# Attention and two MLPs on one core: sizes in one transfer, near distances first, keys from ScalarE, late low parts of g on GpSimd

### What is the reference?

```python
keep = is_global | is_local
dist = np.where(is_global & ~is_local, float(n_local), np.abs(rel))
scores = np.where(keep, scores - slopes * dist, -1e9)
a = np.exp(scores - max); a = a / (sum(a) + 1e-9)
x = a @ v                                       # 1536 x 512
h = x @ w_in;  x = np.maximum(0.01 * h, h) @ w_out
h = x @ w_in2
g = (a0 + a1*h + a2*h**2 + a3*h**3) / (1 + |b0|*|h| + |b1|*h**2 + 1e-6)
out = g @ w_out2
```

### Which lines change?

- The two sizes are one array and one transfer, as are the coefficients a and b. SyncE issues the queries, ScalarE the first two tiles of keys, ahead of and behind its table load.
- Distances are computed for 128 columns ahead of the branch, and for the other 256 behind the scores of pair 0. `NEAR_DONE` takes the place of `DISTANCES_DONE` in GpSimd's wait.
- GpSimd makes the first tables 0 and 1, then scales pair 0; tables 2 and 3 follow pairs 0 and 1, and the splits of the first two input weights stand behind the scaling of pairs 2 to 5.
- For steps 92, 93 and 94 of 96, g is written in `num` and its low part is taken by GpSimd. The last two output weights are split into parts of `xT_hi` and `xT_lo` that are no longer in use, without a wait.
- The second of the last four output tiles is copied by VectorE, the others by ScalarE.

```diff
+    LATE = 2 * STEPS - 4
+        def late(n):
+            return LATE <= n < 2 * STEPS - 1
+        def out_weights(n):
+            if n < 2 * STEPS - 2:
+                return wo_hi[:, n % 2], wo_lo[:, n % 2]
+            return xT_hi[:, n % 2, 0:512], xT_lo[:, n % 2, 0:512]
...
-            sp.dma_start(counts[:, 0:2], n_global.bitcast(I32).partition_broadcast(P)).then_inc(small_in, 16)
-            sp.dma_start(counts[:, 2:4], n_local.bitcast(I32).partition_broadcast(P)).then_inc(small_in, 16)
-
-            load_queries_and_keys(0)
+            sp.dma_start(counts[:], sizes.bitcast(I32).partition_broadcast(P)).then_inc(small_in, 16)
+
+            load_queries(0)
             load_values(0)
+            load_queries(1)
+            load_values(1)
             load_weights_in(0, 0)
-            load_queries_and_keys(1)
-            load_values(1)
...
+            def late_low_g(n):
+                pool.wait_ge(g_hi_done, n + 1)
+                pool.tensor_tensor(g_lo[:, n % GRING], num[:, n % 3], g_hi[:, n % GRING].bitcast(F32),
+                                   ALU.subtract).then_inc(late_g_lo, 1)
...
                 if 0 <= n - LAG + 1 < 2 * STEPS:
                     split_w_out(n - LAG + 1)
+                if late(n - LAG):
+                    late_low_g(n - LAG)
...
-                pool.wait_ge(setup, DISTANCES_DONE)
-                for hp in range(KD):
-                    make_first_tables(hp)
-                    if hp == 0:
-                        high_w_in(0)
-                low_w_in(0)
+                pool.wait_ge(setup, NEAR_DONE)
+                make_first_tables(0)
+                make_first_tables(1)
                 for s in range(AHEAD + 4):
                     if s < AHEAD:
                         scale_p(s)
-                    if s == 1:
-                        high_w_in(1)
-                    if s == 2:
-                        low_w_in(1)
+                    if s < 2:
+                        make_first_tables(s + 2)
+                    if s in (2, 4):
+                        high_w_in(s // 2 - 1)
+                    if s in (3, 5):
+                        low_w_in(s // 2 - 1)
                     if s >= 4:
                         split_early_x(s - 4)
...
+            load_keys(0)
             act.preload_act_table_set("natural_log_exp_and_others")
+            load_keys(1)
...
             def low_g(n):
                 src = h_bank(n) if n < STEPS else work(n)
+                if late(n):
+                    return
...
+            def distances_within(c):
+                rel, key = tmp[0].bitcast(I32)[:, c], tmp[1].bitcast(I32)[:, c]
+                within, beyond, others = tmp[2][:, c], tmp[3][:, c], tmp[4][:, c]
+                dve.tensor_scalar(beyond, rel, count[:, 1:2], BIG, ALU.is_ge, ALU.mult).then_inc(setup, 1)
+                dve.tensor_scalar(others, key, count[:, 0:1], BIG, ALU.is_ge, ALU.mult).then_inc(setup, 1)
+                chain[0] += 2
+                dve.wait_ge(setup, chain[0])
+                link(dve.tensor_tensor(beyond, rel, beyond, ALU.max))
+                dve.scalar_tensor_tensor(within, others, count[:, 1:2], beyond, ALU.max, ALU.min).then_inc(setup, 1)
+                chain[0] += 1
...
+            distances_within(slice(0, P))
...
                     if s < AHEAD:
                         negated_scores(s)
+                    if s == 0:
+                        distances_within(slice(P, 3 * P))
```

More of the change, by code:

```diff
@@ L20, with attention_mlp_mlp @@
 BIG = float(2 ** 38)
-def attention_mlp_mlp(nc, q, k, v, n_global, n_local, w_in1, w_out1, w_in2, w_out2, a, b, out):
+def attention_mlp_mlp(nc, q, k, v, sizes, w_in1, w_out1, w_in2, w_out2, coefficients, out):
     B, KD, _, S = q.shape
@@ L41, in attention_mlp_mlp @@
     COUNTS_DONE = 4
-    DISTANCES_DONE = COUNTS_DONE + 4
+    NEAR_DONE = COUNTS_DONE + 4
+    DISTANCES_DONE = NEAR_DONE + 4
+    LATE = 2 * STEPS - 4
     EARLY_WEIGHTS = 7
@@ L213, in attention_mlp_mlp @@
         g_lo_done = sem("g_lo_done")
+        late_g_lo = sem("late_g_lo")
         s2_done = sem("s2_done")
@@ L227, in attention_mlp_mlp, with low_g_signal @@
         out_copied = sem("out_copied")
+        second_out_copied = sem("second_out_copied")
         out_sent = [sem(f"out_sent{i}") for i in range(4)]
+        def late(n):
+            return LATE <= n < 2 * STEPS - 1
+        def low_g_signal(n):
+            if late(n):
+                return late_g_lo, n - LATE + 1
+            return g_lo_done, n + 1 if n < LATE else LATE + 1
+        def out_weights(n):
+            if n < 2 * STEPS - 2:
+                return wo_hi[:, n % 2], wo_lo[:, n % 2]
+            return xT_hi[:, n % 2, 0:512], xT_lo[:, n % 2, 0:512]
         G = {n: sem("g_" + n) for n in (
@@ L261, in _, with load_queries @@
         def _(sp):
+            def load_queries(i):
+                b_, t = tile_of(i)
+                sp.dma_start(q_in[:, i % 2], q[b_].rearrange("g p s -> p g s")[:, :, P * t:P * t + P]
+                             ).then_inc(qk_in[i % 2], 16)
             def load_queries_and_keys(i):
                 b_, t = tile_of(i)
[L264 to L267, removed]
+                sp.wait_ge(s_ready, 2 * KD * (i - 1))
+                load_queries(i)
                 for c0, k0, n in key_window(t):
@@ L324, in load_weights @@
                 load_weights_out(mlp, f)
-            sp.dma_start(counts[:, 0:2], n_global.bitcast(I32).partition_broadcast(P)).then_inc(small_in, 16)
-            sp.dma_start(counts[:, 2:4], n_local.bitcast(I32).partition_broadcast(P)).then_inc(small_in, 16)
-            load_queries_and_keys(0)
+            sp.dma_start(counts[:], sizes.bitcast(I32).partition_broadcast(P)).then_inc(small_in, 16)
+            load_queries(0)
             load_values(0)
+            load_queries(1)
+            load_values(1)
             load_weights_in(0, 0)
-            load_queries_and_keys(1)
-            load_values(1)
-            sp.dma_start(rat_a, a.partition_broadcast(P)).then_inc(coef_in, 16)
-            sp.dma_start(rat_b, b.partition_broadcast(P)).then_inc(coef_in, 16)
+            sp.dma_start(coef[:, 0:6], coefficients.partition_broadcast(P)).then_inc(coef_in, 16)
             load_weights_in(0, 1)
@@ L368, in _ @@
                 sp.wait_ge(iota_done, 8)
-                sp.wait_ge(setup, DISTANCES_DONE)
+                sp.wait_ge(setup, NEAR_DONE)
                 load_weights_out(0, 0)
@@ L393, in _ @@
             for r in range(T // P):
-                sp.wait_ge(out_copied, r + 1)
+                if r == T // P - 3:
+                    sp.wait_ge(second_out_copied, 1)
+                else:
+                    sp.wait_ge(out_copied, r + 1 if r < T // P - 3 else r)
                 sp.dma_start(out[r * P:(r + 1) * P, :], out_sb[:, r % 4]).then_inc(out_sent[r % 4], 16)
@@ L458, in split_w_out @@
                 pool.wait_ge(w_out_s[f], 16 * (n // STEPS + 1))
-                if n >= 2:
+                if 2 <= n < 2 * STEPS - 2:
                     pool.wait_ge(s2_done, n - 1)
                 src = w_raw[:, f, 512:1024]
-                pool.tensor_scalar(wo_hi[:, n % 2], src, 1.0, 1.0, ALU.mult, ALU.mult).then_inc(wo_hi_done, 1)
+                hi, lo = out_weights(n)
+                pool.tensor_scalar(hi, src, 1.0, 1.0, ALU.mult, ALU.mult).then_inc(wo_hi_done, 1)
                 pool.wait_ge(wo_hi_done, n + 1)
-                pool.tensor_tensor(wo_lo[:, n % 2], src, wo_hi[:, n % 2].bitcast(F32),
-                                   ALU.subtract).then_inc(wo_lo_done, 1)
+                pool.tensor_tensor(lo, src, hi.bitcast(F32), ALU.subtract).then_inc(wo_lo_done, 1)
+            def late_low_g(n):
+                pool.wait_ge(g_hi_done, n + 1)
+                pool.tensor_tensor(g_lo[:, n % GRING], num[:, n % 3], g_hi[:, n % GRING].bitcast(F32),
+                                   ALU.subtract).then_inc(late_g_lo, 1)
             def scale_p(j):
@@ L656, in product_out @@
                 tb, f = divmod(m, NF)
-                g, w = n % GRING, n % 2
+                g = n % GRING
                 if n == 0 and part == 0:
@@ L661, in product_out @@
                     pe.wait_ge(wo_lo_done, n + 1)
-                    pe.wait_ge(g_lo_done, n + 1)
+                    pe.wait_ge(*low_g_signal(n))
+                high, low = out_weights(n)
                 for c in (2 * part, 2 * part + 1):
@@ L673, in product_out @@
                     if mlp == 0:
-                        ops = [(wo_hi[:, w, sl], g_hi[:, g]), (wo_hi[:, w, sl], g_lo[:, g]),
-                               (wo_lo[:, w, sl], g_hi[:, g])]
-                    else:
-                        ops = [(g_hi[:, g, sl], wo_hi[:, w]), (g_hi[:, g, sl], wo_lo[:, w]),
-                               (g_lo[:, g, sl], wo_hi[:, w])]
+                        ops = [(high[:, sl], g_hi[:, g]), (high[:, sl], g_lo[:, g]), (low[:, sl], g_hi[:, g])]
+                    else:
```

(52 more changed lines are left out.)

### What does the profiler show before the change?

How to read it: one execution, slowest core, us unless ns; L and a number is a source line. 1 busy time by engine, 2 the same in 40 slices (tenths; PEclk the granted TensorE clock), 3 DMA queues, 4 the chain that set the end, 5 groups by cost and what they waited for, 6 DMA issues and landing times.

```text
span 639.8 us, 9408 instructions
## 1 busy us (share of the span) xinstructions
PE 614.1 (96%) x2900; PEld 501.7 (78%) x2900; DVE 439.0 (69%) x966; ACT 363.6 (57%) x809; POOL 460.7 (72%) x598
## 2 busy tenths in 40 slices
PE   2898899999999999999999999999999999999996
PEld 1556688888878888888888888888888888888884
DVE  4673477667687776734222269888888888888885
ACT  3774355555566555623222267666676666866664
POOL 5675878888877888777766676777666767776652
PEclk9999799999999999999999999999999999999999
DMA  7765054741212121003333310000010000100001
GB/s 164 198 169 161 7 138 127 215 140 34 66 34 80 38 66 34 18 5 98 99 99 99 99 33 1 1 1 0 2 67 0 2 0 2 67 1 1 1 1 66
DMA packets 63575, 38.95 MB, mean 61 GB/s; under 512 B 8736, under 2 KB 57888, under 8 KB 63520
## 3 DMA queue, kind: packets, MB, share of 16 engines
q1 hardware_dynamic: 63520, 38.29, 20.8%
HBM read 34.08 MB, written 3.15 MB: 58 GB/s over the span
## 4 chain that ended last, share of the span: by engine, by line
PE 91%; DVE 4%; POOL 3%; issue 1%; ACT 1%; DMA 1%; SPq 0%; DVEq 0%; POOLq 0%
PE ps L649 41%; PE ps L680 39%; PE ps L580 3%; PE ps L564 2%; PE ps L592 2%; POOL arena L473 1%; PE ps L547 1%; PE ps L607 1%; PE ps L605 1%; PE ps L606 1%; DVE arena L1021 1%; DMA counts<-in_n_local_dram 1%; POOL wi_lo L453 0%; POOL arena L487 0%; DVE g_lo L1087 0%
## 5 line engine op out<-in xcount | busy, mean ns | idle before, releaser
L649 PE MATMUL ps<-xT_hi,wi_hi 128*128 128x512 f32 x384 | 151.0, 393 | 4.6 <-POOL wi_lo L453 3.1
L649 PE MATMUL ps<-xT_hi,wi_lo 128*128 128x512 f32 x384 | 153.4, 399 | 0.0
L649 PE MATMUL ps<-xT_lo,wi_hi 128*128 128x512 f32 x384 | 151.4, 394 | 0.0
L464 POOL TENSOR_TENSOR wo_lo<-w_raw,wo_hi 128x512 fp32r<-128x512 f32 x96 | 125.0, 1302 | 8.0
L453 POOL TENSOR_TENSOR wi_lo<-w_raw,wi_hi 128x512 fp32r<-128x512 f32 x96 | 124.3, 1295 | 7.9
L462 POOL TENSOR_SCALAR wo_hi<-w_raw 128x512 fp32r<-128x512 f32 x96 | 60.8, 633 | 52.9 <-PE ps L680 52.9
L448 POOL TENSOR_SCALAR wi_hi<-w_raw 128x512 fp32r<-128x512 f32 x96 | 59.6, 621 | 46.3 <-PE ps L649 44.2
L875 ACT ACTIVATE g_hi<-ps 128x512 fp32r<-128x512 f32 x96 | 57.8, 602 | 54.3 <-DVE ps L1081 46.4
L1087 DVE TENSOR_TENSOR g_lo<-ps,g_hi 128x512 fp32r<-128x512 f32 x96 | 66.0, 687 | 33.0 <-ACT g_hi L875 32.6
L649 PEld LDWEIGHTS ps<-xT_hi,wi_hi 128*128 128x128 f32 x384 | 72.7, 189 | 20.0 <-POOL wi_lo L453 3.5
L649 PEld LDWEIGHTS ps<-xT_lo,wi_hi 128*128 128x128 f32 x384 | 72.7, 189 | 14.3
(11 more groups left out here) (81 smaller groups left out, 1134.2 us busy)
## 6 DMA issues: line engine op xcount, KB each, us to landing
w_raw<-in_moe_w_in_dram SPq DMA_DIRECT2D x32, 256.0 KB, 2.9
w_raw<-in_moe_w_out_dram SPq DMA_DIRECT2D x32, 256.0 KB, 3.2
arena<-in_k_dram SPq DMA_DIRECT2D x60, 64.0 KB, 2.4
arena<-in_q_dram SPq DMA_DIRECT2D x56, 64.0 KB, 2.3
arena<-in_v_dram SPq DMA_DIRECT2D x12, 256.0 KB, 3.8
out_dram<-arena SPq DMA_DIRECT2D x12, 256.0 KB, 2.1
arena<-in_v_dram SPq DMA_DIRECT2D x10, 192.0 KB, 3.1
arena<-in_k_dram SPq DMA_DIRECT2D x4, 448.0 KB, 5.4
```

The source lines that it names most:

```text
L464: pool.tensor_tensor(wo_lo[:, n % 2], src, wo_hi[:, n % 2].bitcast(F32), ALU.subtract).then_inc(wo_lo_done, 1)
L649: mm = pe.matmul(dst, ws[:, n % 2, w], xs[:, kd, tok], start=i == 0, stop=i == 3 * KD - 1)
```

### How long did it take before?

| | us |
|---|---|
| median of 3 runs | 643.18 |
| the profiled execution | 641.62 |
| its span | 639.8 |
| TensorE (PE) busy | 614.1 (96%) |
| GpSimd (POOL) busy | 460.7 (72%) |
| VectorE (DVE) busy | 439.0 (69%) |
| ScalarE (ACT) busy | 363.6 (57%) |
| PE's share of the chain that ended last | 91% |

### What was expected?

TensorE was taken to carry 91% of the chain, leaving gains only in the first and last 20 us. 643.2 - 1.35 (end) - 0.9 (start) gave 641.0 us, 8 times in 10 between 638.9 and 643.1.

### Faster or slower?

About level: a run takes 0.45% less time than it did.

| | before | after |
|---|---|---|
| median, us | 642.93 (641.73 to 643.46, 6 runs) | 639.96 (638.56 to 640.33, 6 runs) |
| ratio, with its 95% interval | | 0.9955 (0.9942 to 0.9969) |
| the profiled execution, its span | 641.62, 639.8 | 640.33, 638.4 |
| PE / POOL busy | 614.1 / 460.7 | 614.7 / 463.4 |

The change takes 2.97 us off the medians, but only 1.3 us off the two profiled executions. So one of the two traces isn't like the run that the median stands for. Of 53 timed executions of the kernel before, in this and the later comparisons, 13 lie between 641.07 and 641.98 us, 40 between 642.72 and 644.07 us, and none in between. The trace of before (641.62 us) is of the quick kind.

A forecast was written before the change was run, and what follows sets the result against it.

The forecast's parts named there:

- the end: Last 20 us: low parts of g for steps 93 and 94 go from VectorE to idle GpSimd, 1.35 us gained.
- the start: First 20 us: of about 3 us saved there most will not reach TensorE, 0.9 us gained.
- ScalarE's logarithm and exponential of step 95: Near the kernel's end: they end just in time once the low parts of g are on GpSimd.
- GpSimd's low parts are ready when TensorE comes to them: At the end, steps 93 and 94: about 1.3 us each on GpSimd, ready in time as output weights are split earlier.
- The copy of one output tile by VectorE gains nothing: At the very end: no gain, because the last copy waits for the last matmul.
- the first scaling of pair 0: At the start: no longer waits for a weight split of 1.27 us, may start near 10 us instead of 13.11.
- the sizes: At the start: one transfer instead of two may bring both sizes some 1.7 us sooner.
- the near distances: At the start: distances over 128 instead of 384 columns save about 0.9 us more.
- the way to end slower: Moved splits delay pairs 5 and 6, half clock before the first MLP lasts longer: 645.5 us; slower has chance 0.07.

The follow-up runs named there:

- the start alone: The changed kernel with its late part undone, so only the start is new against the kernel before: 641.66 us, ratio 0.9978.

### Why was the prediction right or wrong?

The kernel was measured at 639.96 us, 2.97 us under before; 641.0 us, 2.2 us under 643.2, had been predicted. The direction was right, and the range of 638.9 to 643.1 us held the time. Two sizes were wrong, and in part they cancel: the end gave more than predicted, by a gain in clock that the prediction had no term for, and the start gave less.

**The main cause.** The change shortens the end of the kernel twice. First the path: from the start of the product in of step 94 to the start of the last product out it is 16.00 us before and 14.80 us after. Second the clock: before, TensorE waits 1.9 us ahead of its last product, and behind that wait the granted clock can fall to half. In an execution of 643.24 us it fell, and the last twelve matmuls took 4.33 us; in one of 641.62 us it didn't, and they took 3.00 us; after the change, where the wait is 0.56 us, they took 2.98 us. With the wait of the kernel before filled by matmuls that nobody reads, and nothing of the change in it, the kernel took 641.96 us beside 643.11 us, with the last product starting as late as before: 1.15 us (0.1 to 1.5 by the interval), from the clock alone. None of its ten executions was above 642.5 us, where 40 of 53 of the kernel before are; that these 40 are the ones with the half clock at the end is worked out from this, as only two executions of before were profiled. With only the late part of the change (low parts of g on GpSimd, the last output weights split without a wait, one output tile copied by VectorE) it took 640.34 us beside 643.25 us.

Between an ordinary execution of before (643.24 us, span 641.4) and the profiled one of after (span 638.4) the 3.0 us add up as follows: 0.33 us at the product in of step 94 (617.68 and 617.35 us), 1.19 us of path behind it, 1.35 us of the last product itself (4.33 and 2.98 us), and 0.13 us behind the last matmul.

**The end (1.35 us predicted).** This is the step that failed most, in size. The prediction moved the low parts of g of the last steps but one from VectorE, whose chain ended last, to GpSimd. Those of two steps do leave that chain (0.60 and 0.69 us before), GpSimd does them in 1.31 us each, and the next steps move up: measured 1.20 us of path. ScalarE's logarithm and exponential of step 95 end at 628.35 us, and VectorE takes the result up at 628.38 us: just in time, as predicted. The prediction took the last product at full clock, as the trace of before shows it, and so left out the 1.15 to 1.35 us of clock. The trace was of one of the quick executions (13 of 53), and in it that half clock didn't occur.

**GpSimd's low parts are ready when TensorE comes to them: right but for 0.2 us.** GpSimd's low part of step 94 runs from 627.15 to 628.46 us, and TensorE's product starts at 628.60 us, 0.18 us later than before. It costs nothing, as the last product still waits 0.56 us for its own low part.

**The copy of one output tile by VectorE gains nothing: right.** ScalarE copies the last tile at 635.15 us, 0.02 us behind the last matmul, as before.

**The start (0.9 us predicted).** This term was too large. The single steps that lead up to the first scaling of pair 0 were about right. VectorE has the sizes at 4.17 us and not at 5.36 us, 1.2 us sooner where 1.7 was predicted; the near distances take 1.1 us and not 1.9; the first scaling starts at 10.31 us where "near 10" was said. Most of it doesn't reach TensorE, as said: from 20.2 to 25.5 us the chain is GpSimd's, with 0.59 and 1.24 us of weight split between scalings. The third product in starts at 66.73 us, at 67.31 us in an ordinary execution of before, so 0.6 us is left there, and 0.33 us at 617 us. Other pairs of traces that differ in the start alone agree at the product in of step 94: 0.27 us with the late part in both kernels (617.62 and 617.35 us), 0.16 us with the late part in neither (617.33 and 617.17 us), 0.38 us where matmuls that nobody reads kept TensorE busy ahead of the third product in (616.38 and 616.00 us). So 0.2 to 0.4 us was gained where 0.9 was counted. The medians give 0.4 us on top of the late part (640.34 and 639.96 us, with ranges that overlap), but 1.6 us for the start alone. The two changes alone add up to 4.5 us where together they gave 2.97. A likely reason is that with the new start alone fewer executions have the half clock at the end, a gain that the late part makes anyway: six of ten took 641.03 to 641.75 us, where one in four of before is quick, and in the profiled one the last twelve matmuls took 3.02 us. That isn't shown.

**The half clock at 66 us (the way to end slower).** The prediction's way to end slower was that the moved weight splits delay later scalings by more than the start gains, and that the stretch at half clock behind TensorE's wait near 65 us grows. Neither came: the third product in starts no later than in an ordinary execution of before, and the stretch lasted 3.4 us after the change, 6.8 and 3.4 us in two traces of before. With TensorE kept busy ahead of that product the kernel before took 641.02 us and the changed one 638.88 us, and the product in of step 94 started 1.30 and 1.35 us sooner than in traces with a stretch of 3.4 us; that is what such a stretch costs, before and after. A longer one is hidden in part: in the trace of before with 6.8 us the third product in and the product out behind it took 1.15 us more than in the one with 3.4 us, and from the start of the former to step 94 the difference is only 0.41 us. The timeline of the changed kernel, 72.5 to 75.5 us, VectorE's rows and then GpSimd's:

```profile
72.63 0.77 DVE L1076 TENSOR_TENSOR k_stack<-arena,k_stack 64x256 fp32r<-64x256 f32 x1 [4.14 <-ACT k_stack L836]
73.32 1.51 DVE L1079 TENSOR_TENSOR k_stack<-arena,k_stack 64x256 fp32r<-64x256 f32 x1
74.86 0.70 DVE L1127 SCALAR_TENSOR_TENSOR ps<-ps,arena 128x512 f32<-128x512 f32 x1
```

```profile
73.21 1.34 POOL L477 TENSOR_TENSOR wi_lo<-w_raw,wi_hi 128x512 fp32r<-128x512 f32 x1
```

VectorE's low part of the keys (L1079) takes 0.42 us at 79.45 us in the same trace, and 1.51 us here, from 73.32 us until shortly after GpSimd's subtraction is done at 74.55 us. GpSimd works through its weight splits one after another from 64.7 us on, whatever TensorE's clock is, so VectorE comes to its next step at nearly the same time (74.86 us, and 74.96 us in the first trace of before, whose half clock lasted 3.4 us longer), and TensorE waits for its results. The page "SBUF — State Buffer" of the Trainium skill, section "SBUF: two separate sides", says that a VectorE operation with two inputs in SBUF and a GpSimd operation that reads SBUF exclude each other for a whole instruction; both kinds are met here, and by that rule, the trace agrees: 1.51 us and not 0.42.

### What carries over to other kernels?

Compare the profiled execution with the median before building a sum on it: here it was 1.3 us under the median of its kernel, and the piece that it lacked was nearly half of what the change gained. Where executions come in two kinds, a difference of medians also holds a change of their shares: the start alone gave 1.6 us by the medians and 0.2 to 0.4 us in the traces. A short wait of TensorE ahead of its last work can cost its length and the clock behind it, here 1.2 and 1.35 us; look at the granted clock by windows there, and take the wait away or fill it. To see what a half clock costs, fill the wait ahead of it with matmuls that nobody reads and time that, and check in a trace that the path stayed as it was.

### What did the runs show of the hardware?

- The granted clock fell to half with waits of TensorE as short as 1.35 us (at 22 us, in the changed kernel with the first weight splits behind pairs 2 and 3, where a wait of 0.65 us ended 1.5 us ahead of it) and 1.94 us (ahead of the last product before). Behind the latter it fell in the trace of 643.24 us and didn't in that of 641.62 us, with the same instructions and a wait of 1.93 us. Behind 0.56 us, in the changed kernel, it didn't fall.
- The fall doesn't always come while the engine waits. It came at 22.0 us, 0.2 us before the wait's end, in the first of these cases, and at 635.0 us in the second, 1.3 us behind the first matmul after the wait. Behind the wait of about 3 us near 65 us it came at 65.6 us, inside the wait, in one trace of before and ended at 72.5 us, and in the other it came at 68.4 us, 1.1 us after the matmuls had begun again, and lasted 3.4 us.
- The small matmuls of the start take about 1.8 times their later time (1.23 and 0.70 us for four of 64x256), with the same code until about 17.9 us in one execution of before and about 20.5 us in another, while the granted clock of the profile reads 1.00 throughout. The page "TensorE: Matmul & The Clock Gate" of the Trainium skill, Part 1, says that the clock is at 1.2 GHz until activity releases it, and that the point of release differs from run to run; by that rule, the trace agrees in the durations, though not in the column of the granted clock. The page has ±0.5 us for the spread of that point; here two executions lie 2.6 us apart, and the measurement decides.
